# Square sums folded to 64 partitions, and the last output tile handled by channel halves

## What was changed

The squares of channels 64 to 127 of each chunk are written to partitions 0 to 63 of two other buffers (half of `rinv`, which is free then, and a new `y_fold`). GpSimd adds four 64-partition pieces in three adds in place of two 128-partition ones in one. The high part of the sum is written to partitions 0 to 63 and the low part to partitions 64 to 127 of one tile, so that one matmul with ones sums both. For the last tile of the output, each chunk of 128 channels is copied out of PSUM and stored by itself, the first after its own last matmul.

```diff
--- before.py
+++ after.py
@@ -14,6 +14,7 @@
 P = 128
 TOKENS, D = 6016, 256
 DC = D // P
+HALF = P // 2
 FF1, FF2 = 2048, 1536
 F1, F2 = FF1 // P, FF2 // P
 
@@ -137,9 +138,11 @@
 
         y = sbuf("y", [P, DC, TILE])
         y_sq = sbuf("y_sq", [P, DC, TILE])
-        ss_hi = sbuf("ss_hi", [P, TILE], F32R)
-        ss_lo = sbuf("ss_lo", [P, TILE], F32R)
+        ss_split = sbuf("ss_split", [P, TILE], F32R)
+        ss_hi, ss_lo = ss_split[0:HALF, :], ss_split[HALF:P, :]
+        y_fold = sbuf("y_fold", [HALF, TILE])
         rinv = sbuf("rinv", [P, TILE])
+        upper_sq = [rinv[0:HALF, :], y_fold[:, :]]
         minus_half_mean, rms = y_sq[:, 0, :], y_sq[:, 1, :]
 
         bank = [ctx.enter_context(nc.psum_tensor(f"bank{i}", [P, TILE], F32)) for i in range(BANKS)]
@@ -229,6 +232,11 @@
             def store_x(t):
                 sp.wait_ge(x_normalised, DC * (t + 1))
                 sp.dma_start(columns(xnT_t, t), y[:, :, 0:width(t)]).then_inc(x_stored, 16)
+
+            def store_last(t):
+                for c in range(DC):
+                    sp.wait_ge(y_copied, 2 * TILES + c)
+                    sp.dma_start(columns(outT_t, t)[:, c, :], y[:, c, 0:width(t)]).then_inc(out_stored, 16)
 
             def store_out(t):
                 sp.wait_ge(y_copied, TILES + t + 1)
@@ -284,8 +292,8 @@
                 load_x(xnT_t, t + 2, TILES + t + 2, t % 2)
                 store_out(t)
             store_out(TILES - 2)
-            store_out(TILES - 1)
-            sp.wait_ge(out_stored, 16 * TILES)
+            store_last(TILES - 1)
+            sp.wait_ge(out_stored, 16 * (TILES + 1))
 
         @block.gpsimd
@@ -310,10 +318,16 @@
 
             def rms_sums(t):
                 w = width(t)
-                pool.wait_ge(y_squared, t + 1)
-                pool.tensor_tensor(y_sq[:, 0, 0:w], y_sq[:, 0, 0:w], y_sq[:, 1, 0:w], ALU.add).then_inc(ss_summed, 1)
+                total = y_sq[0:HALF, 0, 0:w]
+                pool.wait_ge(y_squared, 3 * t + 1)
+                pool.tensor_tensor(total, total, y_sq[0:HALF, 1, 0:w], ALU.add).then_inc(ss_summed, 1)
+                for c in range(DC):
+                    pool.wait_ge(y_squared, 3 * t + c + 2)
+                    pool.wait_ge(ss_summed, 3 * t + c + 1)
+                    pool.tensor_tensor(total, total, upper_sq[c][:, 0:w], ALU.add).then_inc(ss_summed, 1)
                 pool.wait_ge(ss_hi_done, t + 1)
-                pool.tensor_tensor(ss_lo[:, 0:w], y_sq[:, 0, 0:w], f32(ss_hi[:, 0:w]), ALU.subtract).then_inc(ss_lo_done, 1)
+                pool.tensor_tensor(ss_lo[:, 0:w], total, f32(ss_hi[:, 0:w]), ALU.subtract).then_inc(ss_lo_done, 1)
+                pool.wait_ge(ss_lo_done, t + 1)
 
             def normalise(t):
 
@@ -454,12 +468,16 @@
             def y_square(t):
                 w = width(t)
                 act.wait_ge(y_copied, t + 1)
-                act.activation(y_sq[:, :, 0:w], y[:, :, 0:w], ACT.Square).then_inc(y_squared, 1)
+                act.activation(y_sq[0:HALF, :, 0:w], y[0:HALF, :, 0:w], ACT.Square).then_inc(y_squared, 1)
+                if not known(t, 1):
+                    act.wait_ge(x_normalised, DC * t)
+                for c in range(DC):
+                    act.activation(upper_sq[c][:, 0:w], y[HALF:P, c, 0:w], ACT.Square).then_inc(y_squared, 1)
 
             def ss_high(t):
                 w = width(t)
-                act.wait_ge(ss_summed, t + 1)
-                act.activation(ss_hi[:, 0:w], y_sq[:, 0, 0:w], ACT.Copy).then_inc(ss_hi_done, 1)
+                act.wait_ge(ss_summed, 3 * (t + 1))
+                act.activation(ss_hi[:, 0:w], y_sq[0:HALF, 0, 0:w], ACT.Copy).then_inc(ss_hi_done, 1)
 
             def root(t, buf):
 
@@ -511,6 +529,13 @@
                     act.wait_ge(out_stored, 16 * t)
                 act.activation(y[:, :, 0:w], y_psum[:, buf, :, 0:w], ACT.Copy).then_inc(y_copied, 1)
 
+            def y_last(t, buf):
+                w = width(t)
+                act.wait_ge(out_stored, 16 * t)
+                for c in range(DC):
+                    act.wait_ge(hidden_used, STEPS1 + F2 * (t + 1) + c)
+                    act.activation(y[:, c, 0:w], y_psum[:, buf, c, 0:w], ACT.Copy).then_inc(y_copied, 1)
+
             def tile2(i, buf, first=False):
                 t = 2 * i + buf
                 for f in range(F2):
@@ -529,7 +554,7 @@
                     tile2(i, buf)
             tile2(PAIRS - 1, 0)
             tile2(PAIRS - 1, 1)
-            y_out2(TILES - 1, 1)
+            y_last(TILES - 1, 1)
 
         @block.vector
@@ -766,13 +791,14 @@
                                            [a[:, buf, c, 0:w] for a in (x_hi, x_lo)], c == 0, c == DC - 1)
                 return product
 
-            def down(left, f, buf, w, chunks):
+            def down(left, f, buf, w, chunks, last=False):
 
                 for c in range(DC):
                     product = three_passes(y_psum[:, buf, c, 0:w], [a[:, f, c * P:(c + 1) * P] for a in left],
                                            [a[:, f % SLOTS, 0:w] for a in (hidden_hi, hidden_lo)],
                                            f == 0, f == chunks - 1)
-                product.then_inc(hidden_used, 1)
+                    if c == DC - 1 or last:
+                        product.then_inc(hidden_used, 1)
 
             def up1(t, f, buf):
                 s = F1 * t + f
@@ -805,21 +831,20 @@
                     pe.wait_ge(rms_ready, 2 * (t - 1))
                 down((wo1_hi, wo1_lo), f, buf, width(t), F1)
 
-            def down2(t, f, buf):
+            def down2(t, f, buf, last=False):
                 pe.wait_ge(hidden_lo_done, STEPS1 + F2 * t + f + 1)
                 if f == 0 and known(t, 2):
                     pe.wait_ge(rms_ready, 2 * (TILES + t - 1))
                 elif f == 0:
                     pe.wait_ge(y_copied, TILES + t - 1)
-                down((wo2_hi, wo2_lo), f, buf, width(t), F2)
+                down((wo2_hi, wo2_lo), f, buf, width(t), F2, last)
 
             def square_sum(t, buf):
 
                 w = width(t)
                 out = y_psum[:, buf, 0, 0:w]
                 pe.wait_ge(ss_lo_done, t + 1)
-                pe.matmul(out, ones_r[:, :], ss_hi[:, 0:w], start=True, stop=False)
-                pe.matmul(out, ones_r[:, :], ss_lo[:, 0:w], start=False, stop=True).then_inc(ss_total, 1)
+                pe.matmul(out, ones_r[:, :], ss_split[:, 0:w], start=True, stop=True).then_inc(ss_total, 1)
 
             def tile1(t, buf, last=False):
                 for f in range(F1):
@@ -840,7 +865,7 @@
                         up2(t, ahead, buf)
                     elif not last:
                         up2(t + 1, ahead - F2, 1 - buf)
-                    down2(t, f, buf)
+                    down2(t, f, buf, last and f == F2 - 1)
                     if f == 7 and known(t, 1):
                         square_sum(TILES - 1, 1)
 
```

## What the kernel has to compute

```python
qn = q / (norm(q, axis=1) + 1e-6); kn = k / (norm(k, axis=1) + 1e-6)
s = kn.T @ qn / tau                          # 256 x 256
x = v @ softmax(s)                           # 6016 x 256
h = maximum(x @ w_in, 0);  x = (h * h) @ w_out               # d_ff 2048
rms = sqrt(mean(x * x, axis=-1) + 1e-6);  xn = x / rms * rms_g
out = (silu(xn @ w_gate) * (xn @ w_val)) @ w_out2            # d_ff 1536
```

## Where the time went without the edit

| | |
|---|---|
| median of 3 runs | 1161.64 us (1161.35 to 1162.31) |
| the profiled execution, its time | 1161.39 us |
| the profiled execution, its span | 1159.4 us |
| TensorE matmuls, busy | 1150.3 us (99% of the span), 5166 |
| VectorE, busy | 550.3 us (47%) |
| ScalarE, busy | 531.7 us (46%) |
| GpSimd, busy | 210.5 us (18%) |
| chain of waits that ended last | PE 97%, DMA 1%, DVE 1% |
| granted TensorE clock | 1.0 of full speed |
| store of an output tile, 512 KB, from issue to landing | 3.0 us (median of 11) |

### Profiler output for the unedited kernel

How to read it: one execution, slowest core, us unless ns; L and a number is a source line. 1 busy time by engine, 2 the same in 40 slices (tenths; PEclk the granted TensorE clock), 3 DMA queues, 4 the chain that set the end, 5 groups by cost and what they waited for, 6 DMA issues and landing times.

```text
span 1159.4 us, 14285 instructions
## 1 busy us (share of the span) xinstructions
PE 1150.3 (99%) x5166; PEld 965.2 (83%) x5166; DVE 550.3 (47%) x762; ACT 531.7 (46%) x819; POOL 210.5 (18%) x175
## 2 busy tenths in 40 slices
PE   8999999999999999999999999999999999999998
PEld 7788888888888888888988888888888888888888
DVE  6875656655656556555534333333333333333333
ACT  6765555555555555555534333333333333333332
POOL 0100453443232232232403000000000000000000
PEclk9999999999999999999999999999999999999999
DMA  9710022021011011011010110101101010000000
GB/s 358 267 41 1 1 78 78 1 77 37 1 37 38 1 36 36 0 33 37 1 37 14 55 37 1 37 1 36 36 0 36 0 36 27 9 32 0 19 19 14
DMA packets 21102, 46.48 MB, mean 40 GB/s; under 512 B 1856, under 2 KB 3904, under 8 KB 20800
## 3 DMA queue, kind: packets, MB, share of 16 engines
q1 hardware_dynamic: 20480, 45.36, 11.1%
q10 hardware_dynamic: 576, 0.52, 0.1%
HBM read 33.56 MB, written 12.32 MB: 40 GB/s over the span
## 4 chain that ended last, share of the span: by engine, by line
PE 97%; DMA 1%; DVE 1%; ACT 0%; issue 0%; SPq 0%; DVEq 0%
PE bank L700 19%; PE bank L701 19%; PE bank L702 19%; PE y_psum L700 13%; PE y_psum L701 13%; PE y_psum L702 13%; PE bank L707 2%; DMA qk_raw<-k 1%; DMA qk_raw<-q 0%; PE y_psum L821 0%; PE y_psum L822 0%; DVE sq_sum L543 0%; DVE sq_sum L550 0%; ACT qk_sq L387 0%; DVE q_rnorm L595 0%; DVE win_lo L557 0%
## 5 line engine op out<-in xcount | busy, mean ns | idle before, releaser
L702 PE MATMUL y_psum<-hidden_hi,wo_lo 128*128 128x512 f32 (+1 forms) x672 | 258.5, 385 | 0.0
L700 PE MATMUL y_psum<-hidden_hi,wo_hi 128*128 128x512 f32 (+1 forms) x672 | 258.5, 385 | 0.0
L701 PE MATMUL y_psum<-hidden_lo,wo_hi 128*128 128x512 f32 (+1 forms) x672 | 258.4, 385 | 0.0
L624 DVE SCALAR_TENSOR_TENSOR bank<-bank,act_out 128x512 f32<-128x512 f32 (+1 forms) x192 | 131.4, 684 | 201.7 <-ACT act_out L430 201.7
L635 DVE TENSOR_TENSOR hidden<-bank,act_out 128x512 f32<-128x512 f32 (+1 forms) x144 | 97.9, 680 | 267.2 <-PE bank L702 263.1
L430 ACT ACTIVATE act_out<-bank 128x512 f32<-128x512 f32 (+1 forms) x192 | 113.2, 589 | 185.7 <-PE bank L702 181.0
L444 ACT ACTIVATE hidden_hi<-hidden 128x512 fp32r<-128x512 f32 (+1 forms) x144 | 90.0, 625 | 225.4 <-DVE hidden L635 225.4
L308 POOL TENSOR_TENSOR x_lo<-x_raw,x_hi 128x512 fp32r<-128x512 f32 (+1 forms) x48 | 60.4, 1280 | 535.6 <-ACT x_hi L402 528.8
L441 ACT ACTIVATE act_out<-bank 128x512 f32<-128x512 f32 (+1 forms) x144 | 85.0, 590 | 149.5 <-PE bank L702 149.4
L639 DVE TENSOR_TENSOR hidden_lo<-hidden,hidden_hi 128x512 fp32r<-128x512 f32 (+1 forms) x144 | 98.8, 686 | 111.2 <-ACT hidden_hi L444 111.2
L701 PE MATMUL bank<-x_lo,w_hi 128*128 128x512 f32 (+1 forms) x384 | 147.8, 385 | 0.0
(11 more groups left out here) (99 smaller groups left out, 1274.6 us busy)
## 6 DMA issues: line engine op xcount, KB each, us to landing
x_raw<-vT SPq DMA_DIRECT2D x11, 512.0 KB, 5.2
normalised_x<-y SPq DMA_DIRECT2D x11, 512.0 KB, 3.1
x_raw<-normalised_x SPq DMA_DIRECT2D x11, 512.0 KB, 4.2
outT<-y SPq DMA_DIRECT2D x11, 512.0 KB, 3.0
qk_raw<-q SPq DMA_DIRECT2D x9, 512.0 KB, 8.3
qk_raw<-k SPq DMA_DIRECT2D x9, 512.0 KB, 9.7
win_raw<-w_in SPq DMA_DIRECT2D x4, 512.0 KB, 11.0
qk_raw<-w_out SPq DMA_DIRECT2D x2, 1024.0 KB, 13.0
```

The costliest lines, as they stand in the source:

```text
L624: dve.scalar_tensor_tensor(out=pre, in0=pre, scalar=0.0, in1=act_out[:, f % 2, 0:w], op0=ALU.max, op1=ALU.mult).then_inc(hidden_done, 1)
L700: pe.matmul(out, left[0], right[0], start=start, stop=False)
L701: pe.matmul(out, left[0], right[1], start=False, stop=False)
L702: return pe.matmul(out, left[1], right[0], start=False, stop=stop)
```

## On the chip

The kernel needs nearly the same time, 0.3% less.

The changed kernel took 1158.28 us (median of 9 runs, 1157.35 to 1158.59) and the kernel before 1161.63 us beside it (9 runs, 1161.32 to 1162.31): ratio 0.997, 95% interval 0.9961 to 0.9978, so 3.35 us less.

A forecast was written before the change was run, and what follows sets the result against it. TensorE, busy for 99% of the span with a wait chain 97% matmuls, was taken to set the time. 1161.64 - 2.7 (matmuls) - 0.5 (end) = 1158.4 us, range 1157.3 to 1160.3.

The forecast's parts named there:

- the end: Last output tile: first half copied under the last three matmuls, store issued 0.3 us earlier, landing 0.2 to 0.3 us sooner; 0.5 us.
- the price of a matmul: TensorE: one ones-matmul removed in each of 12 tiles, 11 at 0.227 us, the narrow last about 0.17; 2.7 us in all.
- The longer chain: ScalarE squares some 1.15 us more, GpSimd adds about 2.8 us more; Relu about 0.6 us late, not reaching TensorE.
- The rival: Longer square and sum chain, or crowding of VectorE, stops TensorE: 10.6 us slower, 1172 us; slower given 0.05.
- a smaller last transfer: End of kernel: the last store moves half of the bytes and should land some 0.2 to 0.3 us sooner.

## Looking back

### Why the prediction was right, and the two terms that were too small

Forecast was 1158.4 us, 2.7 us from matmuls and 0.5 us from the end; measured was 1158.28 us, 3.35 us less than before.

**The main cause: 12 matmuls less on the engine that sets the time.** TensorE is busy for 99% of the span, and the total's evictions followed each other by 44.02 us before and 43.77 us after. From the first transpose to the last matmul it took 1107.39 us before and 1104.49 us after. With the squares folded and the end left as it was, it took 1104.50 us, and the kernel 1159.01 us where the kernel before took 1161.79 beside it. With the one matmul done twice and all else of the change kept, it took 1107.39 us again, and the kernel 1160.77 us. So the matmuls are worth 2.90 us. The Trainium skill's "TensorE: Matmul & The Clock Gate" (Back-to-back issue gap) gives N / 2.4 + 2.5 ns for an isolated matmul at the high clock, which is 216 ns for 512 columns, and about 131 ns in a sustained stream. This trace, at the full granted clock, has 227 ns (44.02 us over 194 matmuls), near the first figure and far from the second.

**Mis-sized, first: the price of a matmul.** The prediction took the mean over the tile, 0.227 us, 2.7 us in all. In place it was 0.25 us in a full tile, and 2.90 us in all. The timeline of TensorE shows where the rest lies. Before, from the first matmul with ones to the ninth matmul behind the pair:

```profile
438.73 0.39 PE L821 MATMUL y_psum<-ss_hi,ones_r 128*128 128x512 f32 x1
...
441.04 0.39 PE L702 MATMUL y_psum<-hidden_hi,wo_lo 128*128 128x512 f32 x1
```

and after, from the one matmul with ones to the ninth behind it:

```profile
436.81 0.39 PE L847 MATMUL y_psum<-ss_split,ones_r 128*128 128x512 f32 x1
...
438.88 0.39 PE L727 MATMUL y_psum<-hidden_hi,wo_lo 128*128 128x512 f32 x1
```

The distance is 2.31 us for ten distances before and 2.07 us for nine after, where ten and nine of the usual 0.227 us would be 2.27 and 2.04 us. The matmuls around those with ones start a few hundredths of a us late in all, and about 0.02 us less so with one of them than with two; the removed matmul gives back its own 0.227 us and these 0.02 us. Why its neighbours start late was not tested.

**The longer chain costs nothing, as forecast.** ScalarE's squares in three instructions end in 2.2 us in place of 1.05 and start the next Relu 0.57 us late (forecast: about 0.6). GpSimd's three adds take 1.28, 1.29 and 1.28 us. The sum is done 0.18 us before ScalarE wants it (forecast: about 0.2); in one of twelve tiles ScalarE waited for it, 1.0 us. The low part is ready 11.6 us before TensorE uses it. The rival, that the longer work stops TensorE and makes the kernel 10.6 us slower, did not come: the stretch of 1107.39 us is the same with the short chain and two matmuls (the kernel before, and the end's change alone) and with the long chain and two matmuls. Means on VectorE don't move either (684 ns for its product in stage 1 and 680 ns for that in stage 2, before and after), so GpSimd's added work does not crowd it.

**Mis-sized, second: the end.** Forecast was 0.3 us from the copy and 0.2 to 0.3 us from a smaller last transfer. From the last matmul's start to the end of the span it took 4.0 us before, 3.2 us after, 3.2 us with the end's change alone, and 3.7 us with the copy by halves and one store. The copy gave its 0.3 us (the prediction put a copy of 384 columns at 0.49 us, where its own two rows give 0.51, and two of them took 0.95 us); the transfer gave 0.5. DMA issues of the kernel before (out<-in, queue, count, KB each, median us from issue to landing):

```profile
outT<-y SPq DMA_DIRECT2D x11, 512.0 KB, 3.0
...
outT<-y SPq DMA_DIRECT2D x1, 384.0 KB, 2.4
```

and after:

```profile
outT<-y SPq DMA_DIRECT2D x2, 192.0 KB, 1.9
```

384 KB land in 2.4 us and 192 KB in 1.9 us. The prediction took its 0.2 to 0.3 us without a row for it. The two rows of the trace before (0.6 us less for 128 KB less) would have said that it was too little, but not the size: in proportion they give 0.9 us for 192 KB less, and it was 0.5. The Trainium skill's "DMA: Bandwidth & Descriptors" (Anatomy of one DMA — SWDGE (gpsimd) path) states 2.0 us and bytes over 436 GB/s for a queue of another kind; by it an estimate for the halved transfer is 0.45 us less, and the trace agrees with that difference (0.5 us), but not with the sum: it would put 384 KB at 2.9 us, where the trace has 2.4.

**Why two terms too small still gave the right time.** By the traces the terms sum to 2.90 + 0.8 = 3.7 us and the medians differ by 3.35 us, with 2.6 to 4.5 us by the interval of the ratio. The profiled execution of the changed kernel was the fastest of nine, whose spans run from 1155.5 to 1156.8 us. Ahead of the first transpose lie the loads and the norms, and the transpose stood at 48.00 us before, at 47.81 after, at 48.90 with the fold alone, at 48.82 with the end alone, at 48.98 with the matmul given back and at 48.76 with the copy by halves and one store, one execution of each. The last four, measured on another occasion than the first two, lie close together whatever part of the change they hold, so this scatter of over 1 us follows no part of it. It is larger than the differences between 3.2, 3.35 and 3.7. So the time can't tell which sum is right; the stretches inside the trace can. That the forecast came within 0.2 us of the measured time is in part luck: its terms were 0.5 us too small in all.

### What to carry to other kernels

On an engine that runs without a gap, an instruction removed is worth about its distance to the next one (here 0.25 us for one of 0.227), and work moved to engines with idle time is free as long as its result is there before the engine that sets the time wants it. Here ScalarE started a Relu 0.57 us late and once waited 1.0 us for the sum, and TensorE lost nothing; the margin that counted was the 11.6 us at TensorE. A gain of a few tenths of a us at the end is read from the last matmul's start to the end of the span, since the start of the kernel scatters by more than that. Halve the last transfer as well as the last copy: here the transfer gave 0.5 us and the copy 0.3 us.

### Not expected of the hardware

- An instruction on 64 partitions cost what it does on 128: 1.28 us for GpSimd's add of 64x512 and 1.29 for 128x512, 1.04 us for ScalarE's square of 64x1024 and 1.05 for 128x1024. So folding to half the partitions saved neither engine any time here; it paid only through the matmul that it made needless.
- ScalarE's square from partitions 64 to 127 to partitions 0 to 63 took 0.61 to 0.63 us for 512 columns, as its copy of 512 columns within its own partitions (0.62 us).
- One matmul of 128 rows that sums a high and a low part stacked by partitions took the slot of one of two (0.23 us to the next), so the stacking itself cost TensorE nothing.
